# Products of constants in the routing: moved out of the two sums to the waits ahead of them, and the first tile's rows turned ahead of the second sums

## The chip, the cores and the metric

One core of a Trainium2 chip runs the whole kernel, so nothing here is shared with another core. The metric is device microseconds of one execution: the kernel before takes 530.83 us as the median of three runs (530.51 to 531.3). Everything in the profile comes from one profiled execution of it.

## The reference, cut to what matters

Three stages follow one another: attention with a band of 128 keys and 4 sink keys over 2 x 8 heads of 768 tokens, a layer of 8 experts of which each token uses one (or none, if its skip score isn't positive), and a dense layer with an exponential unit. The change lies between the first and the second. What is computed there:

```python
x = attn_out.transpose(0, 2, 1, 3).reshape(B * S, H * D)   # 1536 tokens x 512
do_compute = (x @ w_skip) > 0
logits = xc @ w_gate                   # xc = x[do_compute]
e_idx = np.argmax(logits, axis=1)
gate_w = softmax(logits)[arange, e_idx]
for e in range(8):
    h = np.maximum(xc[e_idx == e] @ w1[e], 0.0)
    y[e_idx == e] = gate_w * (h @ w2[e])
out[do_compute] = xc + y
```

## The kernel before, in words

The 1536 tokens are 12 tiles (NT) of 128. The kernel sorts the computed tokens by expert into chunks of 128 rows, each chunk of one expert, and works through the chunks. To do so it must turn "which expert has each token" into "which token stands in each row of each chunk". This routing runs between the attention and the first chunk, mostly on VectorE (DVE) and TensorE (PE), in an order that is written out by hand for each engine; an engine works through its own list and waits on semaphores.

The steps, with the lines of the code:

- DVE finds each token's expert as a one-hot tile `hot_b` (lines 1191 to 1199). PE waits for it (`route_step, HOT`), counts the tokens of each expert (line 1553) and ranks them (lines 1556 to 1561).
- DVE works out each token's slot (lines 1217 and 1219) and compares it with the 128 lanes: `here`, in three instructions for the token tiles 0 to 5, 6 to 9, and 10 and 11 (line 1222). `HERE` holds these bounds.
- The first sums (line 1578): 24 products, two for each token tile, of `here` with the token numbers give `ps_source`, the tokens of chunk 0. DVE makes integers of them (`source_i`, line 1226) and signals `first_named`. GpSimd (POOL), which waited for that, gathers the 128 rows of chunk 0 from DRAM into `xg` with an indirect DMA (line 742) and so raises `xg_loaded`.
- DVE goes on with classes of tokens for the last stage (`member`, `lower`, lines 1230 to 1234); PE waits for them (`order_step, CLASSED`) and ranks the places (lines 1584 to 1588).
- DVE finds which chunk each token is in (lines 1241 to 1246), and writes `here` again, now with the row inside the chunk (line 1249). The second sums (line 1599), again 24 products, name the tokens of all other chunks. DVE's last step of this part (line 1264) signals `all_named`, which POOL wants before it gathers chunk 1.
- `turn(0)` (lines 1565 to 1569) waits for `xg` and transposes the 128 gathered rows in four 128x128 pieces into `ps_x`. ScalarE (ACT) copies them to `xg_t` (line 891) and keeps the rows as they are (line 892); then the first chunk's products with w1 (line 1628) start. They are followed by the sums of gates (line 1609) and lists (line 1617, which wants DVE's nine `there` tiles of line 1286), by `turn(1)`, and by the products with w2 into `ps_y`.

`fill(n)` (lines 1543 to 1546) issues n products of two constant tiles, 128x128 by 128x512 in bf16, into `ps_h[1]`. Nothing reads them. The kernel has them in the waits of the routing and, before the change, also inside both sums, one ahead of each third token tile:

```python
for t in range(NT):
    if t % 3 == 2:
        fill(1)
    if t in HERE:
        pe.wait_ge(here_ready, ...)
    for m in range(2):
        last = pe.matmul(ps_source..., here[:, t, :], ...)
```

Before the change `turn(0)` stands after the second sums, the signal on `down_done` and two more fills. SyncE issues no DMA between line 617 (the stores of tokens) and the loads of weights that follow the first splits.

Of the kernel before, what the change touches and what calls it, by code (L numbers as in the profile page):

```python
# [22 lines left out]
def build(nc, q_t, k_s, v_p, n_sink, window, w_skip, w_gate, w1, w2, w_in, w_out, out):  # L23
# [86 lines left out]
    with ExitStack() as ctx:  # L110
# [1259 lines left out]
        def _(pe):  # L1370
# [172 lines left out]
            def fill(n):  # L1543
                for _ in range(n):
                    pe.matmul(ps_h[1][:], ones[:], tri[:].rearrange("p (o k) -> p o k", o=1).broadcast_to([P, KP, P]),  # L1545
                              start=True, stop=True)

            pe.wait_ge(const_done, 9)
            fill(7)
            pe.wait_ge(route_step, HOT)  # L1550
            rank = ps_rank[:, 0:NT * E].rearrange("p (t e) -> p t e", e=E)
            for t in range(NT):
# [12 lines left out]
            def turn(g):  # L1565
                pe.wait_ge(xg_loaded, g * 16 + 16)
                for c in range(DC):
                    last = pe.transpose(ps_x[:, c, :], xg[:, c * P:(c + 1) * P], identity[:])  # L1568
                last.then_inc(xg_turned, 1)

            fill(4)
            for t in range(NT):
                if t % 3 == 2:
                    fill(1)
                if t in HERE:
                    pe.wait_ge(here_ready, HERE.index(t) + 1)
                for m in range(2):
                    last = pe.matmul(ps_source[:, 0:1], here[:, t, :], token_id[:, m, t, :],
                                     start=(t == 0 and m == 0), stop=(t == NT - 1 and m == 1))
            last.then_inc(sources_summed, 1)  # L1580
            fill(4)
            pe.wait_ge(order_step, CLASSED)
            for t in range(ET - 1):
                pe.matmul(ps_place[:, t + 1:, :], ones[:], member[:, t:t + 1, :].broadcast_to([P, ET - 1 - t, E1]),
# [3 lines left out]
                last = pe.matmul(ps_place, ones[:], lower[:, t:t + 1, :].broadcast_to([P, ET, E1]),  # L1588
                                 start=False, stop=(t == ET - 1), skip_group_check=True)
            last.then_inc(places_ranked, 1)  # L1590
            fill(4)
            pe.wait_ge(first_named, 1)
            for t in range(NT):
                if t % 3 == 2:
                    fill(1)
                if t in HERE:
                    pe.wait_ge(here_ready, len(HERE) + HERE.index(t))
                for m in range(2):
                    last = pe.matmul(ps_source[:, 0:CHUNKS], here[:, t, :], named[:, m, t, :],
                                     start=(t == 0 and m == 0), stop=(t == NT - 1 and m == 1))  # L1600
            last.then_inc(sources_summed, 1)
            pe.wait_ge(routed, 1)
            pe.sem_inc(down_done, 1)
            fill(2)
            turn(0)
            def sum_gates():
                pe.wait_ge(gates_named, 1)
                for t in range(NT):
                    last = pe.matmul(ps_gates[:, 0:3 * CHUNKS], here[:, t, :], gates_as[:, :, t, :],
                                     start=(t == 0), stop=(t == NT - 1))  # L1610
                last.then_inc(gates_summed, 1)
# [182 lines left out]
```

## Time and profile before

| what | value |
|---|---|
| median of 3 runs | 530.83 us (530.51 to 531.3) |
| the profiled execution's own time | 531.29 us |
| its span | 529.5 us |
| PE busy | 520.4 us, 98% of the span |
| DVE busy | 275.4 us, 52% |
| ACT busy | 219.3 us, 41% |
| POOL busy | 50.7 us, 10% |
| the routing, from the last product of the attention to the first of the experts | about 117 to 133 us of the span |

Time is in microseconds from the span's start unless ns stands beside it. PE is TensorE's matmul part, PEld its load of weights. The end of a matmul in the profile is modelled: one issued in a stream is listed with its whole way through the engine, so that the durations of neighbours overlap, and a group "x7" of 1.67 us spans from the first's start to the last's end. The granted clock (PEclk) is 1.00 for 2.4 GHz and 0.50 for 1.2 GHz. "x <-y" at the end of a row names who ended the idle time before it. `ps_place` is one of the `ps_x` tiles, and the profile names it ps_x.

### The profile page before, as it was taken

How to read it: one execution, taken by the hardware profiler on the slowest of the kernel's cores; microseconds unless marked ns; L12 is line 12 of the kernel's file. 1: busy time of each engine (PE TensorE's matmuls, PEld its weight loads, DVE VectorE, ACT ScalarE, POOL GpSimd, SP SyncE). 2: the span in 40 equal slices, each digit the busy share in tenths (PEclk: the TensorE clock that was granted, in tenths of full speed). 3: DMA queues.
4: the chain of work that ended last, by engine and by line, in shares of the span. 5: the costliest groups of instructions: out<-in, count | busy, mean ns of one | idle time of the engine just before them, and what ended most of it. 6: DMA issues, size and time to landing. Idle time of an engine off the chain costs nothing.

```text
span 529.5 us, 9208 instructions
## 1 busy us (share of the span) xinstructions
PE 520.4 (98%) x3344; PEld 443.9 (84%) x3345; DVE 275.4 (52%) x741; ACT 219.3 (41%) x510; POOL 50.7 (10%) x105
## 2 busy tenths in 40 slices
PE   8999999998999999999999999999999999999997
PEld 4777777764899999999899998989989999998996
DVE  6788877757851555557666434333253333433332
ACT  4688766630541444456444224222242222422222
POOL 7000000001101001113200002200013000010000
PEclk9999999997999999999999999999999999999999
DMA  8388995521296599999530001200003000010001
GB/s 224 111 311 313 370 338 177 181 89 53 85 332 231 189 340 367 358 354 350 197 121 0 1 0 41 80 1 0 1 20 100 1 0 0 0 61 0 1 0 61
DMA packets 40685, 72.24 MB, mean 136 GB/s; under 512 B 4036, under 2 KB 10436, under 8 KB 40644
## 3 DMA queue, kind: packets, MB, share of 16 engines
q1 hardware_dynamic: 35746, 61.35, 33.5%
q0 software_dynamic: 2400, 7.87, 4.7%
q10 hardware_dynamic: 2498, 2.51, 1.3%
q8 instruction: 22, 0.36, 0.3%
q14 instruction: 19, 0.16, 0.1%
HBM read 57.56 MB, written 14.16 MB: 135 GB/s over the span
## 4 chain that ended last, share of the span: by engine, by line
PE 96%; DVE 2%; ACT 1%; issue 1%; DVEq 0%; POOL 0%; POOLq 0%
PE ps_out L1703 25%; PE ps_g L1375 25%; PE ps_h L1628 12%; PE ps_y L1375 10%; PE ps_qk L1396 5%; PE ps_pv L1460 5%; PE ps_turn L1426 5%; PE ps_pv L1441 2%; PE ps_pv L1474 1%; PE ps_pv L1439 1%; PE ps_x L1568 1%; PE ps_x L1666 1%; PE ps_turn L1431 1%; PE ps_pv L1401 1%; PE ps_h L1545 1%
## 5 line engine op out<-in xcount | busy, mean ns | idle before, releaser
L1375 PE MATMUL ps_g<-x_hi,w_hi 128*128 128x384 f32 x252 | 85.0, 337 | 0.0
L1375 PE MATMUL ps_g<-x_lo,w_hi 128*128 128x384 f32 x252 | 84.7, 336 | 0.0
L1375 PE MATMUL ps_g<-x_hi,w_lo 128*128 128x384 f32 x252 | 84.6, 336 | 0.0
L1349 DVE TENSOR_SCALAR g_raw<-g_raw 128x384 f32<-128x384 f32 x64 | 23.1, 361 | 117.3 <-ACT g_raw L948 117.3
L948 ACT ACTIVATE g_raw<-ps_g 128x384 f32<-128x384 f32 x64 | 31.5, 492 | 125.6 <-PE ps_g L1375 122.9
L1703 PE MATMUL ps_out<-w_hi,g_hi 128*128 128x512 f32 x192 | 75.4, 393 | 0.2
L1703 PE MATMUL ps_out<-w_hi,g_lo 128*128 128x512 f32 x192 | 75.4, 393 | 0.0
L1703 PE MATMUL ps_out<-w_lo,g_hi 128*128 128x512 f32 x192 | 75.4, 393 | 0.0
L1628 PEld LDWEIGHTS ps_h<-xg_t,up_w 128*128 128x128 f32 x576 | 65.6, 192 | 1.6 <-ACT xg_t L891 0.9
L1628 PE MATMUL ps_h<-xg_t,up_w 128*128 128x128 f32 x576 | 65.9, 275 | 0.7 <-ACT xg_t L891 0.7
L814 ACT ACTIVATE prob<-prob,low 128x288 f32<-128x288 f32 (+1 forms) x96 | 48.4, 505 | 29.3 <-DVE low L1030 29.0
L952 ACT ACTIVATE g_hi<-g_raw 128x384 fp32r<-128x384 f32 x64 | 33.7, 526 | 62.2 <-DVE g_raw L1352 62.2
L1357 DVE TENSOR_TENSOR g_lo<-g_raw,g_hi 128x384 fp32r<-128x384 f32 x64 | 35.7, 558 | 36.1 <-ACT g_hi L952 36.1
L1375 PEld LDWEIGHTS ps_g<-x_hi,w_lo 128*128 128x128 f32 x252 | 47.3, 188 | 2.4
L1375 PEld LDWEIGHTS ps_g<-x_hi,w_hi 128*128 128x128 f32 x252 | 47.3, 188 | 2.3
L1375 PEld LDWEIGHTS ps_g<-x_lo,w_hi 128*128 128x128 f32 x252 | 47.3, 188 | 0.0
L1030 DVE CUSTOM_DVE_ANT_0 prob<-ps_qk,bias 128x288 f32<-128x288 f32 (+1 forms) x96 | 37.5, 427 | 13.3 <-PE ps_qk L1396 12.6
L1703 PEld LDWEIGHTS ps_out<-w_hi,g_lo 128*128 128x128 f32 x192 | 36.0, 188 | 8.2
L1703 PEld LDWEIGHTS ps_out<-w_hi,g_hi 128*128 128x128 f32 x192 | 36.0, 188 | 6.4 <-ACT g_hi L952 0.5
L1703 PEld LDWEIGHTS ps_out<-w_lo,g_hi 128*128 128x128 f32 x192 | 36.1, 188 | 5.5
L1352 DVE SCALAR_TENSOR_TENSOR g_raw<-ps_g,g_raw 128x384 f32<-128x384 f32 x64 | 35.7, 558 | 2.2
L906 ACT ACTIVATE h_hi<-ps_h 128x512 fp32r<-128x512 f32 x18 | 10.8, 597 | 61.8 <-PE ps_h L1628 61.8
(197 smaller groups left out, 743.3 us busy)
## 6 DMA issues: line engine op xcount, KB each, us to landing
raw<-in_moe_w SPq DMA_DIRECT2D x16, 1024.0 KB, 6.0
up_w<-in_moe_w SPq DMA_DIRECT2D x16, 1024.0 KB, 10.5
raw<-in_moe_w_in SPq DMA_DIRECT2D x4, 1024.0 KB, 5.7
raw<-in_moe_w_out SPq DMA_DIRECT2D x4, 1024.0 KB, 5.5
rows<-zeros SPq DMA_DIRECT2D x2, 1792.0 KB, 10.7
v_pair<-in_v SPq DMA_DIRECT2D x8, 384.0 KB, 5.8
rows<-x_tok SPq DMA_DIRECT2D x6, 512.0 KB, 5.3
k_pair<-in_k SPq DMA_DIRECT2D x7, 432.0 KB, 5.1
```

The source lines that it names most:

```text
L814: act.activation(out_, out_, ACT.Exp, bias=low[:, n % 4:n % 4 + 1], scale=-1.0, accum_out=sums[u // 2 % 4][:, n % 4, :]).then_inc(prob_rea ...
L948: act.activation(g_raw[f % GB][:], ps_g[f % 2][:, 0:TW], ACT.Exp).then_inc(g_exp_done, 1)
L952: act.activation(g_hi[f % GB][:], g_raw[f % GB][:], ACT.Copy).then_inc(g_hi_done, 1)
L1030: dve.tensor_tensor_reduce(out=prob_of(u, h), in0=ps_qk[n % 4][:, 0:w], in1=bias_of(u % QT), scale=-SCALE, scalar=BIG, op0=ALU.add, op1=AL ...
L1352: dve.scalar_tensor_tensor(out=g_raw[f % GB][:], in0=ps_g[f % 2][:, 0:TW], scalar=0.0, in1=g_raw[f % GB][:], op0=ALU.max, op1=ALU.add).the ...
L1357: dve.tensor_tensor(g_lo[f % GB][:], g_raw[f % GB][:], g_hi[f % GB][:], ALU.subtract).then_inc(g_lo_done, 1)
L1375: last = pe.matmul(to, w, x, start=start and m == 0, stop=stop and m == 2)
L1396: pe.matmul(ps_qk[(2 * u + h) % 4][:, 0:w], q_pair[p % 2][rows, i * P:(i + 1) * P], k_pair[p % 2][rows, first:first + w], start=True, stop ...
L1426: last = pe.transpose(ps_turn[h][:, m, :], prob_of(u, h)[:, c:c + P], identity[:])
L1460: last = pe.matmul(ps_pv[g % 2][cols, u % 2 * P:(u % 2 + 1) * P], v_pair[p % 2][:, tile, cols], prob_t[u % 2][:, h, m, :], start=(u % 2 == ...
L1628: last = pe.matmul(ps_h[i][:, f, :], up_w[half][i][:, c, f * P:(f + 1) * P], xg_t[:, c, :], start=(c == 0), stop=(c == DC - 1))
L1703: return pe.matmul(ps_out[i][:], act[f % GB][:, i * P:(i + 1) * P], weight, start=(f == 0 and act is g_hi and weight is high), stop=(f == ...
```

## The change

Fills are moved and counted anew, and `turn(0)` is moved up. Nothing on another engine is edited.

```diff
             pe.wait_ge(const_done, 9)
-            fill(7)
+            fill(13)
             pe.wait_ge(route_step, HOT)
...
-            fill(4)
+            fill(7)
             for t in range(NT):
-                if t % 3 == 2:
-                    fill(1)
                 if t in HERE:
                     pe.wait_ge(here_ready, HERE.index(t) + 1)
...
             last.then_inc(sources_summed, 1)
-            fill(4)
+            fill(5)
             pe.wait_ge(order_step, CLASSED)
...
             last.then_inc(places_ranked, 1)
-            fill(4)
+            fill(7)
+            turn(0)
             pe.wait_ge(first_named, 1)
             for t in range(NT):
-                if t % 3 == 2:
-                    fill(1)
                 if t in HERE:
                     pe.wait_ge(here_ready, len(HERE) + HERE.index(t))
...
             last.then_inc(sources_summed, 1)
             pe.wait_ge(routed, 1)
             pe.sem_inc(down_done, 1)
-            fill(2)
-            turn(0)
```

Before, there are 30 fills: 7, 1, 4, 4 inside the first sums, 4, 4, 4 inside the second sums, and 2. After, there are 33: 13, 1, 7, 5 and 7, none of them inside a sum or behind the second one.

## Rows read from the trace of the kernel before

**Rows 1.** The page: busy time of each engine; shares of the chain that ended last.
```profile
PE 520.4 (98%) x3344; PEld 443.9 (84%) x3345; DVE 275.4 (52%) x741; ACT 219.3 (41%) x510; POOL 50.7 (10%) x105
PE 96%; DVE 2%; ACT 1%; issue 1%; DVEq 0%; POOL 0%; POOLq 0%
```
**Rows 2.** Chain of waits, 122 to 134 us: start, length, engine, tile, line.
```profile
123.28 0.27 PE ps_source L1578 x4
123.55 0.45 PE ps_h L1545
124.00 0.14 PE ps_source L1578 x6
...
125.83 0.16 DVE source_i L1226
...
130.07 0.14 issue
130.20 0.25 PE ps_source L1599 x4
130.45 0.23 PE ps_h L1545
...
131.81 0.45 PE ps_h L1545 x2
132.26 0.45 PE ps_x L1568 x4
132.73 0.61 ACT xg_t L891
```
**Rows 3.** Stretches: busy time of PE, PEld, DVE, ACT, POOL, granted clock, DMA.
```profile
117.00:122.20 5.20, 3.73 (x39) 1.90 (x39) 3.69 (x18) 0.28 (x1) 0.00 (x0) 1.00 0.33 119
122.20:129.00 6.80, 6.41 (x54) 3.08 (x53) 4.93 (x15) 0.00 (x0) 1.51 (x1) 0.50 0.00 0
129.00:250.00 121.00, 119.80 (x882) 109.06 (x881) 67.21 (x96) 53.00 (x71) 15.93 (x29) 1.00 0.81 284
```
**Rows 4.** Timeline: start, length, engine, line, what [idle before].
```profile
117.16 1.67 PE L1545 MATMUL ps_h<-tri,ones 128*128 128x512 bf16 x7
119.95 0.26 DVE L1199 SCALAR_TENSOR_TENSOR hot_b<-scores,hot 128x96 bf16<-128x96 f32 x1
120.26 0.45 PE L1553 MATMUL ps_count<-ones,hot_b 128*8 128x12 bf16 x12 [1.43 <-DVE hot_b L1199]
121.00 0.38 PE L1545 MATMUL ps_h<-tri,ones 128*128 128x512 bf16 x1
121.57 1.32 PE L1545 MATMUL ps_h<-tri,ones 128*128 128x512 bf16 x4
122.27 1.90 DVE L1222 TENSOR_TENSOR here<-lane,slot 128x768 bf16<-128x768 f32 x3
126.70 0.25 DVE L1234 TENSOR_TENSOR lower<-class_no,class_of 128x81 bf16<-128x81 f32 x1
127.04 1.51 POOL L742 DMA_INDIRECT xg<-rows,source_i  x1 [16.94 <-issue]
```
**Rows 5.** The same timeline, later.
```profile
129.10 1.89 DVE L1249 TENSOR_TENSOR here<-lane,row_in 128x768 bf16<-128x768 f32 x3
132.10 0.60 PE L1568 MATMUL ps_x<-identity,xg 128*128 128x128 f32 x4
133.38 7.41 PE L1628 MATMUL ps_h<-xg_t,up_w 128*128 128x128 f32 x64 [0.69 <-ACT xg_t L891]
134.18 0.26 POOL L737 COPY source_i<-sources 128x1 int32 x1 [5.62 <-ACT x_keep L892]
136.54 1.85 DVE L1286 TENSOR_SCALAR there<-lane,lane_in 128x128 bf16<-128x128 f32 x9
140.63 0.49 PE L1609 MATMUL ps_gates<-gates_as,here 128*128 128x60 bf16 x12
140.96 0.60 PE L1617 MATMUL ps_x<-listed_as,there 128*128 128x18 bf16 x18
```
**Rows 6.** Line 742, its first instruction alone: issue to landing.
```profile
DMA to landing us min/median/max: 3.8/3.8/3.8
```
**Rows 7.** Line 742, its second instruction alone.
```profile
DMA to landing us min/median/max: 3.4/3.4/3.4
```
## Prediction

> **What bounds the kernel now.** I read the page first: PE is busy for 98% of the span and 96% of the chain that ended last is PE [rows 1]. So a change is worth what it takes out of PE's list at a place where PE's order sets the start of the next work. The chain of waits shows such places in the routing: two stand inside the sums. Between the four and the six products of the first sums lies one fill of 0.45 us; the pattern comes four times, and DVE's `source_i` follows at 125.83 [rows 2]. The second sums have four fills of 0.23 us each on the chain and two more (0.45 us) behind them, then the four transposes, ACT's copy, and the first expert product at 133.38 [rows 2, 5]. From there on PE runs its dense work, so what the routing ends earlier is the gain, if nothing else comes late.
>
> The stretches explain 0.45 against 0.23: from 122.20 to 129.00 us the granted clock was 0.50 (1.2 GHz), before and after it 1.00 [rows 3]. Ahead of that fall PE had waited 1.43 us for `hot_b` [rows 4] and then had the small counting and ranking products.
>
> **The change, part by part.** The sum is made against the profiled execution's own 531.29 us (span 529.5); its median neighbours lie at 530.83, 0.46 lower.
>
> *fill(13) ahead of the count.* Seven fills take 1.67 us with the last one's 0.38 us, so one more costs (1.67 - 0.38) / 6 = 0.215 us at the full clock [rows 4]. Thirteen started at 117.16 have streamed by 117.16 + 13 x 0.215 = 119.96. `hot_b` is ready at 120.21 and the count starts at 120.26. Nothing is late: 0. The wait that hides them has 0.3 us to spare; at the half clock six more fills would cost some 2.6 us and overrun it by 1.1, but the trace has 1.00 here.
>
> *fill(7) ahead of the first sums.* From 121.57 [rows 4]: 121.57 + 7 x 0.215 = 123.08, and the sums start at 123.28 with `here`. 0 on the path, 0.2 us spare. If the clock falls at 122.2 as before, three fills are done by then and four take 0.43 each, so to 123.93, and the sums stream in 24 x 0.023 (0.14 for six [rows 2]) = 0.56 more plus 0.17 of tail: 124.66.
>
> *No fills inside the first sums.* The four fills were 1.80 us of PE. What is late next is DVE: the last part of `here` is ready at 122.27 + 1.90 = 124.17 [rows 4]. The last four products then take about 0.25 us (the group of four at 130.20, [rows 2]) with 0.08 for signals: `source_i` at 124.50 and not 125.83. Gain here: 1.33 us, and no more than 1.33, since DVE bounds it; no less than 1.13 with the clock low. All that DVE and POOL do after `source_i` moves up by it.
>
> *fill(5) ahead of the places.* It starts at about 124.3 and ends at 125.4. `lower` was ready at 126.95, now at 125.62. 0, with 0.2 spare. The place products took 127.01 to 128.25 at the half clock; at the full one between half of that and the same. I take 0.8 (between the two, as they are short products). They end near 126.5.
>
> *fill(7) and turn(0) ahead of the second sums.* Seven fills end at about 128.0. Now PE's list has a new wait, for `xg_loaded`, and queued behind it are the second sums; DVE's line 1264 waits for these, and POOL's second gather for that. When does `xg` land? The gather starts at 127.04 and lands 3.8 us later [rows 4, 6], at 130.84; before, the transposes stood in PE's list until 132.10 for reasons of order alone. Moved up by 1.33 it lands at 129.51. The next gather has 3.4 [rows 7], so 129.1 is the early bound; no row bounds the late side closer than the other gathers, which ran beside weight traffic that this stretch doesn't have (DMA 0.00 in 122 to 129 [rows 3]). I keep 3.8. The transposes start at 129.55, not 132.10: gain in all 2.55 us, in which the 1.33 is contained. It removes the remaining fills of the second sums and the two behind from the path as well; what ends last now is the gather.
>
> Here a page bears on the term. The Trainium skill, DMA: Bandwidth & Descriptors, "Anatomy of one DMA", gives a GpSimd-issued DMA as about 2.0 us plus bytes over 436e3 per us. For 256 KB that estimate is 2.6 us; the row has 3.8 [rows 6], so the trace doesn't agree, and the row is used. By the page's figure `xg` would be there at 128.3, the second sums' last `here` (129.66) would end last instead, and the time would be about 528.0.
>
> *The second sums behind turn(0).* The transposes stream for 0.45 us [rows 2], so the sums run from 130.00. The last part of their `here` is ready at 129.10 + 1.89 - 1.33 = 129.66 [rows 5], before PE gets to it. 24 products at 0.025 (18 in 0.60 with a tail of 0.17, [rows 5]) need 0.60: to 130.60. The first expert product came 133.38 - 132.10 = 1.28 us after the transposes began [rows 5], ACT's copy in between, so it comes at 130.83. The sums lie wholly in the wait for ACT, with 0.2 us spare. Were they 0.035 apiece, they would end at the same time as the wait. 0 on the path.
>
> *What follows.* PE is 2.55 us earlier, DVE only 1.33. The gates' sums start at 138.08, the lists' at 138.41; they want the ninth `there`, done at 136.54 + 1.85 - 1.33 = 137.06 [rows 5]. Reserve 1.3 us. POOL's second gather wants `all_named`, the end of DVE's step that before was done at about 133.2, so 131.9 now; its copy comes at about 132.2 instead of 134.18, its rows 1.1 + 3.4 us later, 136.7, while `turn(1)` is due at 138.9. So the whole 2.55 us should reach the end: 531.29 - 2.55 = **528.7 us**. Against the median I don't subtract again: the spread of the runs before, 0.8 us, is about what the in-sum fills cost more at the half clock (4 x 0.22 = 0.9), which the kernel after no longer has on its path; if the 0.46 is something else, the time is 528.3.
>
> **Rivals.**
>
> *A. As worked out*: 528.7, with 527.8 to 529.1 for the terms' bounds (landing 3.4 to 4.2, the 0.46).
>
> *B. The clock falls all the same in the routing.* For: there is still thin work, the first sums at 123.3 to 124.5 with no fills in them, and a wait for `xg` of 129.5 - 128.0 = 1.5 us, as long as the 1.43 us that came ahead of the fall before. Against: that very 1.43 is filled now. Price: with a fall as before at 122.2, `source_i` is 0.2 later, and the five and seven fills at 0.43 run over: five end at 126.7, the places at 127.9, seven at about 130.0, so the transposes are 0.5 late: 529.2. With a fall under the transposes and second sums it is up to 1.05 (0.45 + 0.60 doubled): 529.8.
>
> *C. The clock falls at the end of the routing and stays low over the first expert products* (the other side). The change takes six fills out of the time right ahead of them and leaves a wait of 1.5 us and one for ACT. The one stay at the half clock in the trace lasted 6.80 us [rows 3]; laid over the 7.41 us of dense products [rows 5] it costs 3.4 us against a gain of 2.55: 532.1. It decides from a stay of 5.1 us on; with half such a stay the time is 530.4, no change. Against: behind the wait of 0.51 us for the second `here` and of 0.69 for `xg_t` the clock stayed at 1.00.
>
> *D. DVE becomes the bound.* If its chain up to the ninth `there` or the splits of weights behind it is later than I have it, only its own 1.33 reaches the end: 530.0. Against: the reserve of 1.3 us above.
>
> **How the numbers follow.** A 0.66, B 0.14, D 0.08, C 0.12, half of it slower and half near no change. 0.2% is 1.06 us, about what a measurement of this kernel can tell from no change; faster means below 529.8. Faster: A and most of B, 0.80. Same: D and half of C, 0.12 with a little of B. Slower: 0.08. The range that leaves out 2 in 10 runs from 527.6 to 530.0: it takes in A with its bounds, B and the edge of D.
>
> **What would show it.** In the profile after: fills from 117.2 to 120.1 with no idle time of over 0.3 us ahead of the count; a granted clock of 1.00 from 122.2 to 129.0; `source_i` near 124.5; the first transposes released by the DMA of `xg` near 129.5 and ahead of line 1599; the first expert product near 130.8, with ACT's `xg_t` as its releaser and not line 1599; line 1617 without a wait for `there`. It is wrong if the clock is 0.50 anywhere in 122 to 140, if `xg` lands more than 4.2 us after its issue, or if a new wait of PE stands between 131 and 260 us.

## The result and the profile after

| kernel | median | lowest to highest | runs |
|---|---|---|---|
| before | 530.46 us | 530.22 to 532.35 | 22 |
| after | 530.2 us | 528.64 to 531.0 | 22 |

The ratio is 0.9983, with a 95% interval of 0.9976 to 0.9991: faster by 0.17%, where 528.7 us was forecast. That is clear of the noise, and less than the 0.2% below which the prediction would have called it no change. The means of the two kernels differ by 0.90 us, the medians by 0.26 us only. The median hides the shape. Sorted, the 22 runs after are two clusters with a gap between them: ten from 528.64 to 529.32 and twelve from 530.12 to 531.0. The profiled execution took 530.38 us, so it shows the upper cluster.

Each timed run also has its granted clock, averaged over the whole span. The profiled executions of this case tell what such a mean stands for: 0.999 or 1.000 where the profile has no stretch at 1.2 GHz, 0.996 or 0.997 where it has one of 3.4 us, 0.992 or 0.993 with one of 6.8 us, and 0.987 with one of 13.7 us. By it, all ten runs of the lower cluster kept the full clock (0.999 or 1.000), and eleven of the twelve upper ones fell once (0.996 or 0.997). The twelfth, 530.12 us at 1.000, lost its time in some other way, which no profile here shows.

The page of the kernel after, busy times and chain, answers to [rows 1]:

```profile
PE 519.9 (98%) x3347; PEld 444.9 (84%) x3348; DVE 275.6 (52%) x741; ACT 219.2 (41%) x510; POOL 50.6 (10%) x105
PE 96%; DVE 1%; DMA 1%; ACT 1%; issue 1%; DVEq 0%; POOLq 0%; POOL 0%
```

PE is as busy as before, but a DMA now has 1% of the chain, which had no share before. The timeline of PE in the kernel after, with the columns of [rows 4], shows it (code behind the first sums stands two to five lines higher than before, so line 1576 was 1578, 1596 was 1599 and 1623 was 1628):

```profile
117.08 2.97 PE L1545 MATMUL ps_h<-tri,ones 128*128 128x512 bf16 x13
120.19 0.45 PE L1553 MATMUL ps_count<-ones,hot_b 128*8 128x12 bf16 x12
...
123.22 0.45 PE L1576 MATMUL ps_source<-token_id,here 128*128 128x1 bf16 x12
123.82 0.59 PE L1576 MATMUL ps_source<-token_id,here 128*128 128x1 bf16 x12 [0.15 <-DVE here L1222]
...
126.28 1.67 PE L1545 MATMUL ps_h<-tri,ones 128*128 128x512 bf16 x7
129.60 0.66 PE L1568 MATMUL ps_x<-identity,xg 128*128 128x128 f32 x4 [1.65 <-DMA xg<-rows,source_i]
130.09 0.76 PE L1596 MATMUL ps_source<-named,here 128*128 128x20 bf16 x24
```

The count isn't late, the first sums end with DVE's `here`, and PE waits 1.65 us for the gathered rows. The chain of waits follows these rows back to DVE's `source_i`:

```profile
124.44 0.17 DVE source_i L1226
...
125.65 3.90 DMA xg<-rows,source_i
129.55 0.04 issue
129.60 0.67 PE ps_x L1568 x4
130.27 0.02 issue
130.29 0.61 ACT xg_t L891
130.90 0.04 issue
```

The first expert product starts at 130.94; it was at 133.38 [rows 5]. So the routing ends 2.44 us earlier. The stretches, with the columns of [rows 3], tell where part of that went:

```profile
117.00:122.20 5.20, 5.02 (x46) 2.45 (x46) 3.73 (x18) 0.28 (x1) 0.00 (x0) 1.00 0.32 115
122.20:129.00 6.80, 5.45 (x59) 2.64 (x57) 6.24 (x16) 0.00 (x0) 1.52 (x1) 1.00 0.12 38
129.00:131.72 2.72, 2.03 (x33) 1.92 (x34) 2.51 (x10) 1.12 (x2) 0.00 (x0) 0.95 0.00 2
131.72:135.13 3.41, 3.41 (x20) 3.41 (x19) 2.60 (x13) 0.00 (x0) 1.43 (x3) 0.54 0.08 16
135.13:250.00 114.87, 114.87 (x829) 105.56 (x828) 62.07 (x76) 53.43 (x71) 14.78 (x26) 1.00 0.84 299
```

The stretch that had 0.50 before has 1.00 now, and there is a new one at the half clock, which lies over the dense expert products. Cut into slices of a quarter of a microsecond, the same view has the fall at about 131.4 and the return at about 134.9: 3.4 us. The sums of the gates, which follow these products, start here:

```profile
139.81 0.49 PE L1604 MATMUL ps_gates<-gates_as,here 128*128 128x60 bf16 x12
```

That is 8.87 us behind the first product; before it was 140.63 - 133.38 = 7.25 [rows 5]. 1.62 of the 2.44 us are given back within the first chunk (a stay of 3.4 us at half speed should cost 1.7), and 0.82 us is left; the span is 0.9 shorter (528.6 against 529.5). Behind 140 us PE has the one wait that it had before, 0.8 us for `x_hi`:

```profile
PE ps_g L1673 <- ACT x_hi L929: 0.8, 1, 0.8
```

### The profile page after: what moved, and what is told of

It is laid out like the page before. It is cut to its first block, busy times and chain, and to the rows that moved or that the text cites. A ratio compares the mean times of both kernels' runs of the same rounds, so it can differ in the third digit from the quotient of the medians.

```text
span 528.6 us, 9214 instructions
## 1 busy us (share of the span) xinstructions
PE 519.9 (98%) x3347; PEld 444.9 (84%) x3348; DVE 275.6 (52%) x741; ACT 219.2 (41%) x510; POOL 50.6 (10%) x105
## 4 chain that ended last, share of the span: by engine, by line
PE 96%; DVE 1%; DMA 1%; ACT 1%; issue 1%; DVEq 0%; POOLq 0%; POOL 0%
PE ps_out L1698 25%; PE ps_g L1375 25%; PE ps_h L1623 13%; PE ps_y L1375 10%; PE ps_qk L1396 5%; PE ps_pv L1460 5%; PE ps_turn L1426 5%; PE ps_pv L1441 2%; PE ps_pv L1474 1%; PE ps_pv L1439 1%; PE ps_x L1568 1%; PE ps_x L1661 1%; PE ps_turn L1431 1%; DMA xg<-rows,source_i 1%; PE ps_pv L1401 1%
## 5 line engine op out<-in xcount | busy, mean ns | idle before, releaser
L1623 PEld LDWEIGHTS ps_h<-xg_t,up_w 128*128 128x128 f32 x576 | 67.2, 196 | 0.9 <-ACT xg_t L891 0.2
L1623 PE MATMUL ps_h<-xg_t,up_w 128*128 128x128 f32 x576 | 67.5, 279 | 0.1
```

What stands on the lines that cost most here:

```text
L1623: last = pe.matmul(ps_h[i][:, f, :], up_w[half][i][:, c, f * P:(f + 1) * P], xg_t[:, c, :], start=(c == 0), stop=(c == DC - 1))
```

## The experiments

Each kernel is the one after with one edit, unless it says "before". Theory 1 is the clock: the schedule gains what was forecast, and a fall of the clock over the first expert products takes 1.6 us back in a part of the executions. Each was timed beside the kernel before on the same chip: the kernels with fill(14), with no fill in the last wait, with turn(0) back, and the first sums alone on one chip, all others on a second. So medians of different kernels compare best within one chip.

Sorted by the mean granted clock of each run, these are the results that the sections below tell one by one:

| kernel | runs | full clock (0.999 to 1.000) | 0.996 or 0.997 | 0.986 to 0.995 |
|---|---|---|---|---|
| after | 22 | 11 | 11 | 0 |
| after, once more | 12 | 9 | 3 | 0 |
| fill(14) in the last wait | 6 | 6 | 0 | 0 |
| the same, once more | 8 | 8 | 0 | 0 |
| no fill in the last wait | 11 | 0 | 4 | 7 |
| turn(0) behind | 12 | 8 | 4 | 0 |
| turn(0) behind, fill(14) | 11 | 11 | 0 | 0 |
| before, first sums cleared | 12 | 5 | 6 | 1 |
| after, fill(7) ahead of the count | 11 | 1 | 6 | 4 |
| before, fill(13) ahead of the count | 11 | 11 | 0 | 0 |
| no fills at all | 11 | 0 | 0 | 11 |
| before, beside these | 83 | 52 | 19 | 12 |

### The wait for the gathered rows filled

```diff
-            fill(7)
+            fill(14)
             turn(0)
```

> The changed kernel with fill(14) instead of fill(7) ahead of turn(0). Fourteen end near 126.28 + 14 x 0.215 = 129.3, before the gathered rows land at 129.55, so the schedule stays as it is. Theory 1 (the clock): in the kernel after, the routing ends 2.4 us earlier as forecast, but in about half of the executions the clock then falls over the first expert products and takes 1.7 us back, because PE has had a wait of 1.65 us and thin work ahead of them. With the wait filled, nearly all executions should lie in one cluster near 528.8, with a granted clock of 1.00 from 117 to 140 in the profile. Rival 1 (the fall comes by chance, whatever stands in this wait): two clusters, 528.8 and 530.4, as in the kernel after, median near 530. Rival 2 (the time goes back somewhere behind 140 us, the clock is beside the point): one cluster near 530.2.

Measured: median 528.81 us, six runs from 528.71 to 529.13; ratio to before 0.9964 (0.9951 to 0.9978). One cluster. The timeline of PE in this kernel, and its granted clock in the stretches:

```profile
126.28 3.19 PE L1545 MATMUL ps_h<-tri,ones 128*128 128x512 bf16 x14
129.60 0.66 PE L1568 MATMUL ps_x<-identity,xg 128*128 128x128 f32 x4
...
138.19 0.49 PE L1604 MATMUL ps_gates<-gates_as,here 128*128 128x60 bf16 x12
```
```profile
122.20:131.00 8.80, 8.27 (x95) 4.52 (x93) 8.04 (x24) 0.71 (x2) 1.52 (x1) 1.00 0.09 30
131.00:138.00 7.00, 7.00 (x63) 7.00 (x64) 6.16 (x25) 2.90 (x4) 1.44 (x3) 1.00 0.15 40
```

The transposes start at the same 129.60 as after, and the first product at the same 130.94, but the gates' sums come 7.25 us behind it, at 138.19. Seven more products that nothing reads make the time shorter than in an execution whose clock falls. That speaks for theory 1 and against rival 2. Against rival 1 six runs alone are little (the fall had come in eleven of 22 runs after); the next experiment decides it.

### The same wait with no fill

```diff
-            fill(7)
             turn(0)
```

> The changed kernel without any fill ahead of turn(0): the wait for the gathered rows grows from 1.65 to about 3.1 us. PE's order is otherwise the same and the fills cover nothing, so the schedule by itself gives the 528.7 of the forecast. Theory 1 (the clock): the fall over the first expert products comes in nearly all executions, and may last longer: nearly all at 530.4 or above, up to 532.1 with a stay of 6.8 us. Rival 1 (chance): the same two clusters as the kernel after. Rival 2: no difference from the kernel after.

Measured: median 531.33 us, eleven runs from 530.35 to 532.31, none in the lower cluster; ratio 1.0006 (0.9996 to 1.0016), so all of the gain is gone. The profile has the half clock from about 129.8 to 136.6. The profiled execution took 532.31 us, and not all of that comes from the edit: its whole routing stands 1.14 us later than after (the count starts at 121.33 against 120.19), since its first products near 5 to 10 us took longer (four 64x288 products 1.33 us against 0.76).

```profile
130.67 1.11 PE L1568 MATMUL ps_x<-identity,xg 128*128 128x128 f32 x4 [3.09 <-DMA xg<-rows,source_i]
```
```profile
130.00:136.50 6.50, 5.77 (x47) 5.61 (x48) 5.06 (x21) 1.11 (x2) 1.43 (x3) 0.50 0.07 13
```

A stay twice as long, over the transposes (1.11 instead of 0.66 us) and the products. All eleven runs have a mean clock of 0.997 or less, all six with fill(14) beside them on the same chip one of 0.999 or 1.000: chance doesn't give that, so rival 1 is out too, and the fills in this wait decide whether the clock falls. With 0, 7 and 14 fills in it, the medians are 531.33, 530.2 and 528.81; the seven come from another series, and once more they had 528.78 (below).

### turn(0) back behind the second sums

```diff
             fill(7)
-            turn(0)
             pe.wait_ge(first_named, 1)
             for t in range(NT):
...
             pe.sem_inc(down_done, 1)
+            turn(0)
```

> The changed kernel with turn(0) back behind the second sums (no fills behind them). The last part of the second `here` is ready at 129.61, so the sums end near 129.8 and the transposes start some 0.1 to 0.2 us later than the 129.60 of the kernel after. Theory 1: moving turn(0) is worth 0.1 to 0.2 us, the rest of the 2.4 us are the fills alone; clusters at 528.9 and 530.5; since the sums now break the wait for the gathered rows, the share of the upper cluster may be lower. Rival (turn(0) ahead carries the second half of the gain, 1.1 us): clusters at 529.8 and 531.5.

Measured: median 529.15 us, twelve runs: seven from 528.91 to 529.17, five from 529.99 to 531.15; ratio 0.998 (0.9967 to 0.9992). The lower cluster lies 0.1 us above that of the kernel after by its median (529.0 against 528.9) and 0.3 us by its fastest run. Four of the twelve runs fell; the fifth upper one, 529.99, has a clock of 1.000. With the clock taken out of it, the same comparison with both kernels at fill(14):

```diff
-            fill(7)
-            turn(0)
+            fill(14)
             pe.wait_ge(first_named, 1)
...
             pe.sem_inc(down_done, 1)
+            turn(0)
```

> The changed kernel with fill(14) ahead of the second sums and turn(0) behind them. With both waits filled the clock should stay at 2.4 GHz, so that the order alone is left to compare with e1_fill14: the second `here` is complete at 129.61, the sums end near 129.85, the transposes start 0.25 us later than 129.60. Theory: one cluster at 529.0 to 529.1, 0.25 us above e1_fill14's 528.81. Rival (turn(0) ahead carries the second half of the gain): 529.9 or above.

Measured: median 529.24 us, eleven runs from 529.0 to 530.26 (two above 530, but at a clock of 1.000, so they aren't the fall); ratio 0.9971 (0.996 to 0.9982). The transposes start at

```profile
129.98 0.64 PE L1568 MATMUL ps_x<-identity,xg 128*128 128x128 f32 x4
```

which is 0.38 later than 129.60, and the medians differ by 0.43 us (529.24 against 528.81), but these were run on two chips. On the same chip the kernel with fill(14) and turn(0) ahead had 529.04 us (below), 0.20 less; in its profile the transposes start at 129.38 and the first product at 130.72, 0.6 us ahead of the 129.98 and 131.30 here. So the move of turn(0) is worth 0.2 to 0.6 us, and the rival's 1.1 us is out.

### Before, with the first sums alone cleared

```diff
-            fill(4)
+            fill(7)
             for t in range(NT):
-                if t % 3 == 2:
-                    fill(1)
                 if t in HERE:
                     pe.wait_ge(here_ready, HERE.index(t) + 1)
```

> The kernel before with only one edit: the four fills of the first sums out of them, and fill(7) instead of fill(4) ahead of them. Worked out: `source_i` 1.33 us earlier where the clock is at 1.2 GHz there, 0.5 where it is at 2.4, because DVE's `here` is ready at 124.17 and ends last; everything behind, second sums with their six fills included, moves by as much. So 529.9 to 530.0 for executions with a whole gain, and no cluster as low as 528.7. Rival (the first sums aren't on the path since PE catches up in the second sums' wait): no difference from before.

Measured: median 530.33 us, twelve runs: six from 529.77 to 530.07, six from 530.58 to 531.87; ratio 0.9996 (0.9985 to 1.0006). The lower half is 0.4 us under the fastest runs of before (530.18), near the 0.5 us that was worked out for a full clock; six of twelve runs have lost it again. I have no profile of one of those, but all six have a mean clock of 0.995 to 0.997, so the clock fell in them (a seventh run, 530.0 us, has 0.997 too). Against before as a whole it is no difference that can be told.

### The wait for the count opened, and filled in the kernel before

The kernel after with the old count of fills ahead of the count:

```diff
-            fill(13)
+            fill(7)
             pe.wait_ge(route_step, HOT)
```

> The changed kernel with fill(7) instead of fill(13) ahead of the count, so that the 1.4 us wait for `hot_b` is open again, as before the change; the wait for the gathered rows keeps its seven fills. Theory 1 (the clock falls where a wait and thin products follow one another): some executions fall in the routing near 122, which costs 0.5 to 1.1 us, some over the expert products as after, which costs 1.7; fewer low ones than the kernel after, median 530 or above. Rival (only the wait for the gathered rows matters): the same two clusters in the same shares as the kernel after, 528.8 and 530.4.

Measured: median 530.32 us, eleven runs from 528.9 to 532.25, only two below 530; ratio 0.9999 (0.9985 to 1.0014). The profiled one had the half clock only from about 130.8 to 134.2, over the expert products; I have no profile of the four runs between 531.2 and 532.25, but their mean clocks of 0.992 to 0.994 are those of a stay of about 6.8 us, which none of the 34 runs after had. In all, the clock fell in ten of the eleven runs (after: 14 of 34). One of the ten took only 528.93 us, so a fall can also cost next to nothing; where it lay isn't known. The rival, the same shares as after, is unlikely by this: opening the wait for the count brings more falls, and longer ones. Where the second 3.4 us lay isn't shown.

The kernel before with the new count of fills there, and nothing else:

```diff
-            fill(7)
+            fill(13)
             pe.wait_ge(route_step, HOT)
```

> The kernel before with one edit: fill(13) instead of fill(7) ahead of the count. The fills end at 119.96, before `hot_b`, so the order of work costs and gains nothing. Theory (the spread of the kernel before, 530.2 to 531.4, is the clock, which falls near 122.2 in a part of the executions and makes the four fills inside the first sums cost 0.45 instead of 0.22 us): nearly all executions at 530.2, median 530.3 against about 530.8. Rival (the spread has another source): clusters and median as before. A third way: the fill of the first wait only moves the fall to the later wait, and the median doesn't move.

Measured: median 530.39 us, eleven runs from 530.29 to 530.96; ratio 0.9997 (0.9988 to 1.0006), and before beside it 530.75 (530.18 to 532.38, 33 runs, fifteen of them above 530.9). In the profile the clock is 1.00 through the routing, and a fill inside the first sums takes 0.24 us of the chain where [rows 2] have 0.45:

```profile
117.00:132.00 15.00, 12.21 (x136) 6.46 (x134) 12.16 (x42) 0.32 (x2) 1.52 (x1) 1.00 0.17 62
```
```profile
123.64 0.24 PE ps_h L1545
123.88 0.13 PE ps_source L1578 x6
...
125.05 0.16 DVE source_i L1226
```

`source_i` starts 4.69 us behind the count (125.05 - 120.36), in the profile of before 5.57 (125.83 - 120.26): the fall of [rows 3] cost 0.88 us. The runs of the kernel before near 531.2 are gone, and so is the low clock: none of the eleven runs is below 0.999, and of before beside it eleven of 33 are at 0.997 or less. So the theory of its spread holds for the larger part: of the fifteen runs of before above 530.9 us ten have the low clock, and five have 0.999 or 1.000 and another cause that no run here names. The ratio can't tell the two kernels apart; what changed is the upper part of the runs.

### No fills in the routing at all

All five `fill` calls of the kernel after left out (33 products of constants).

> The changed kernel with every fill of the routing left out, all 33 (the products of constants that nothing reads). The order of the rest stays, turn(0) ahead of the second sums. If the fills only cost PE time, this is the fastest: 528.7. Theory (clock): PE does little between 117 and 131, the clock is at 1.2 GHz over the transposes and over the first expert products. With a stay over the expert products of 3.4 us it is 530.4 and some tenths for the sums, with 6.8 us 532.1. I expect 531 to 533 and above both kernels.

Measured: median 531.0 us, eleven runs from 530.66 to 531.63; ratio 1.0009 (1.0 to 1.0018). PE has nothing to do that it need not, and the kernel is 2.0 us slower than with 40 fills on the same chip (529.04; 2.2 against the 528.81 of the other). All eleven runs have a mean clock of 0.986 or 0.987. Its stretch:

```profile
121.00:134.50 13.50, 7.72 (x102) 6.80 (x99) 11.11 (x36) 1.12 (x2) 2.53 (x4) 0.50 0.06 21
```

### Fourteen fills and the kernel after, once more and side by side

> The same kernel as e1_fill14, which had only six timed runs, now beside the changed kernel on one chip. If filling the wait for the gathered rows keeps the clock up, again one cluster at 528.7 to 529.1, and 1.2 us or more below the changed kernel's median. If the first six runs were luck, about half of the runs lie at 530.4, as with the changed kernel.

> The changed kernel itself, once more beside e9_fill14_again. Two clusters, 528.6 to 529.3 and 530.1 to 531.0, some half of the runs in each, so a median anywhere between 528.9 and 530.5.

Measured on one chip: fourteen fills 529.04 us (528.63 to 529.45, eight runs, ratio 0.997, 0.996 to 0.9981); the kernel after 528.78 us (528.71 to 530.56, twelve runs, ratio 0.9971, 0.9962 to 0.9981). This time nine of the twelve runs after were in the lower cluster, so the first half of the expectation for fourteen fills (one cluster) held, and the 1.2 us between the medians did not: the kernel after is the faster one here by 0.26 us, and the two ratios are the same. Three of twelve runs with a fall against none of eight can be chance (about one time in five). The profiled execution of the kernel after (530.23 us) and that with fourteen fills (528.63 us), each in the stretch of the first expert products:

```profile
131.00:133.50 2.50, 2.43 (x13) 2.39 (x12) 1.75 (x6) 0.58 (x2) 0.59 (x3) 0.50 0.03 7
```
```profile
131.00:250.00 119.00, 119.00 (x857) 109.27 (x857) 66.05 (x88) 54.38 (x74) 16.95 (x29) 1.00 0.83 293
```

Taken together, 15 of 34 runs of the kernel after lie above 529.6 us, 14 of them with the low clock, and none of the 14 with fourteen fills. How many of a sample do so changes (12 of 22, 3 of 12), and with it the median; where the clusters lie hardly changes.

## Why the prediction was right, and where not

- **The order of work** was as worked out. `source_i` 124.44 (forecast 124.50), transposes 129.60 (129.55) with the DMA as releaser, first expert product 130.94 (130.83) with ACT as releaser: 2.44 us against 2.55. The lower cluster, 528.6 to 529.3, is the forecast 528.7. Which of the two clusters a median shows is luck: 530.2 in the first series, above the forecast's upper end of 530.0, and 528.78 in the second. Against the kernel before, the first ratio (0.9983 of 530.83) gives 529.9, just inside the range.
- **fill(13), fill(7), fill(5) at nothing**: right in the trace, the places' products start behind `lower` and not behind the fills. That was a price for the order only. The experiment on the kernel before shows that fill(13) also does something: it takes the fall near 122 away (none of eleven runs against eleven of 33).
- **The first sums**: 1.33 us where the clock had fallen; 1.39 in the two profiles (125.83 to 124.44). In executions of before whose clock hadn't fallen it is about a third of that: `source_i` comes 4.69 us behind the count there and 4.25 after, 0.44 us, and the lower half of the kernel with that edit alone shows 0.4. The prediction's sum against 531.29 us so holds 0.9 us for the fall that its own profile had caught, and a run of before with the full clock has only some 1.6 us to gain (530.33 to 528.78 in the second series).
- **turn(0) ahead of the second sums**: the transposes start 2.5 us earlier, and the prediction didn't part this between the order and the six fills. It is 0.2 to 0.6 for the order. With the fills gone, the second `here` is complete at 129.61 and the sums would end just behind the gather anyway.
- **The landing of the gather**: 3.8 us forecast, 3.90 on the chain. The estimate of 2.6 us by the Trainium skill, DMA: Bandwidth & Descriptors, "Anatomy of one DMA", is short here too, so this trace doesn't agree with it either.
- **DVE's reserve and the second gather** (rival D): right, line 1612 has no wait for `there`.
- **The clock at the end of the routing** (rival C) is the step that failed, by its chance. "With half such a stay the time is 530.4, no change" is what the profiled execution did, 530.38, and what eleven of 22 runs look like; it had about 0.06 of the chance. The prediction named a clock of 0.50 anywhere in 122 to 140 as a sign of being wrong, and that sign came: the term for the clock over the expert products stood at nothing and measured 1.62 us. The evidence against it was that behind waits of 0.51 and 0.69 us the clock had stayed at 1.00; but the new wait is 1.65 us, nearer to the 1.43 that [rows 4] show ahead of a fall. The prediction said that itself and weighed it too low. The slower form of C, 6.8 us, wasn't seen in the kernel after. It came with the fills of the last wait left out (seven of eleven runs by their mean clock), and a mean clock of that size also with the wait for the count opened (four of eleven).
- **The chances** don't add up as written: D and half of C are 0.14 and not 0.12, the other half of C 0.06 and not 0.08. It changes nothing in the account.
- **The spread of the kernel before** as the price of the in-sum fills at the half clock: 0.9 us forecast, 0.88 measured against the run with fill(13), which shows it for ten of the fifteen runs of before above 530.9 us; the other five kept the full clock. The choice not to subtract the 0.46 us again was right.

So the median moved by 0.26 us, a tenth of the 2.55 worked out, because it lies in the upper cluster, and the mean by 0.90, about a third. Where the fall is taken away, the gain is there: 528.81 and 529.04 us with fourteen fills, 0.9964 and 0.997 of before. That version is as low as the lower cluster of the kernel after and has nothing above 529.45 in 14 runs. Side by side on one chip it was no faster than the kernel after (529.04 against 528.78), so what it buys is that the upper cluster doesn't come, as far as 14 runs can show.

## What to carry to other kernels

Products that only keep TensorE busy belong into waits that another engine sets, not between the instructions of a sum that someone waits for. When an edit shortens a stretch, look at the longest wait that it leaves and at what comes right behind it: a fall of the clock was cheap over the sums and waits of the routing (0.88 us for a stay of 6.8) and cost half of its length over dense products (1.62 us for 3.4). If a median moves less than the trace, sort the runs before explaining it, and set the mean clock of each run beside its time; here two clusters 1.6 us apart, told apart by that clock in 21 of 22 runs, were nearly the whole answer.

## What the runs showed of the hardware

- The half clock came in stays of 3.4 us (131.4 to 134.9 in the kernel after) and of 6.8 us (before, and without fills in the last wait); with no fills at all it lasted from about 120.9 to 134.6.
- Whether the clock falls differs between executions of one kernel with the same order of work: by their mean clock 14 of 34 after, none of 14 with fourteen fills, and all eleven with none in that wait. Which of the executions it takes isn't settled by these runs.
- PE can run slowly where the profile's granted clock reads 1.00: in the profile without fills in the last wait the four 64x288 products at 8.5 us took 1.33 us (0.76 after), and the clock of that stretch is listed as 1.00. That put the whole routing 1.14 us later. Whether the runs of before and after that took longer at a mean clock of 1.000 are of this kind isn't shown.
- Leaving out all 33 products of constants made the kernel slower than leaving them in (531.0 us; on the same chip 528.78 with the 33 and 529.04 with 40 of them).
